# Value products of two key groups at a time become products of four, from one load of 128 partitions

**Profile.** The page is one execution under the profiler, slowest core; times in us unless marked ns, Lnnn a source line. Parts: engine busy times, 40 slices in busy tenths (PEclk is TensorE's granted clock), DMA queues, the critical chain, the costliest instruction groups (busy, mean ns, idle before and its releaser), DMA issues.

```text
span 1153.7 us, 15729 instructions
## 1 busy us (share of the span) xinstructions
PE 1090.8 (95%) x6619; PEld 860.2 (75%) x6619; DVE 492.8 (43%) x850; ACT 357.0 (31%) x745; POOL 208.4 (18%) x159
## 2 busy tenths in 40 slices
PE   6687887969999999999999999999999999999998
PEld 3565653457888888888888888888888888888887
DVE  5456764356334433443343335333533353335331
ACT  5345551142223222322232223232322242224210
POOL 4454421131111011201120112021203021102000
PEclk7668989979999999999999999999999999999999
DMA  8789938932020201010210022001100210000101
GB/s 231 186 216 248 258 100 313 428 135 73 1 73 1 74 1 73 9 65 1 73 51 23 1 73 74 1 1 73 73 1 1 74 73 1 1 1 28 46 37 55
DMA packets 17270, 93.55 MB, mean 81 GB/s; under 512 B 3120, under 2 KB 3504, under 8 KB 13104
## 3 DMA queue, kind: packets, MB, share of 16 engines
q1 hardware_dynamic: 16192, 77.87, 20.7%
q10 hardware_dynamic: 1008, 14.68, 3.8%
HBM read 87.82 MB, written 4.72 MB: 80 GB/s over the span
## 4 chain that ended last, share of the span: by engine, by line
PE 82%; DVE 2%; ACT 1%; issue 0%; DVEq 0%
PE banks L1289 23%; PE banks L1291 23%; PE banks L1290 23%; PE banks L1265 6%; PE banks L1194 1%; PE banks L1255 1%; PE banks L1256 1%; PE banks L1172 1%; PE banks L1184 1%; PE banks L1228 0%; DVE h_lo L980 0%; DVE hid_sum L887 0%; PE banks L1125 0%; ACT w_hi L665 0%; ACT h_hi L665 0%
## 5 line engine op out<-in xcount | busy, mean ns | idle before, releaser
L1289 PE MATMUL banks<-w_hi,h_hi 128*128 128x512 f32 x1152 | 455.3, 395 | 1.4 <-DVE acc L970 1.4
L1291 PE MATMUL banks<-w_hi,h_lo 128*128 128x512 f32 x1152 | 451.9, 392 | 0.0
L1290 PE MATMUL banks<-w_lo,h_hi 128*128 128x512 f32 x1152 | 449.4, 390 | 0.0
L954 DVE SCALAR_TENSOR_TENSOR h_lo<-banks,h_hi 128x512 fp32r<-128x512 f32 (+1 forms) x320 | 203.7, 638 | 486.5 <-ACT h_hi L690 486.3
L690 ACT ACTIVATE h_hi<-banks 128x512 fp32r<-128x512 f32 (+1 forms) x320 | 177.9, 556 | 590.1 <-PE banks L1265 590.1
L1291 PEld LDWEIGHTS banks<-w_hi,h_lo 128*128 128x128 f32 x1152 | 216.3, 188 | 51.8
L1289 PEld LDWEIGHTS banks<-w_hi,h_hi 128*128 128x128 f32 x1152 | 216.6, 188 | 48.1 <-DVE acc L970 1.9
L1290 PEld LDWEIGHTS banks<-w_lo,h_hi 128*128 128x128 f32 x1152 | 216.7, 188 | 47.7
L506 POOL TENSOR_TENSOR w_lo<-ring,w_hi 128x2048 fp32r<-128x2048 f32 x15 | 69.1, 4608 | 446.2 <-ACT w_hi L665 446.2
L1265 PE MATMUL banks<-cT,tst 128*128 128x512 f32 (+1 forms) x320 | 120.0, 377 | 1.3 <-DVE h_lo L954 1.3
L513 POOL TENSOR_TENSOR w_lo<-ring,w_hi 128x512 fp32r<-128x512 f32 x36 | 54.6, 1540 | 258.4 <-ACT w_hi L681 258.0
(11 more groups left out here) (145 smaller groups left out, 660.2 us busy)
## 6 DMA issues: line engine op xcount, KB each, us to landing
ring<-in_wts SPq DMA_DIRECT2D x25, 2048.0 KB, 8.2
ring<-in_wts ACTq DMA_DIRECT2D x7, 2048.0 KB, 12.8
vwin<-in_vwin SPq DMA_DIRECT2D x64, 96.0 KB, 6.5
qk<-in_q SPq DMA_DIRECT2D x16, 288.0 KB, 7.9
qk<-in_k SPq DMA_DIRECT2D x32, 144.0 KB, 9.3
vraw<-in_vpool SPq DMA_DIRECT2D x16, 288.0 KB
out<-acc SPq DMA_DIRECT2D x18, 256.0 KB, 2.0
mask<-in_mask SPq DMA_DIRECT2D x1, 96.0 KB, 2.8
```

Source lines behind the costliest of these rows:

```text
L954: e.scalar_tensor_tensor(out=h_lo[:, g % 2, f, 0:w], in0=z_bank(g, f)[:, 0:w], scalar=0.0, in1=h_hi[:, g % 2, f, 0:w], op0=ALU.max, op1=AL ...
L1289: e.matmul(b[:, :], h_hi[:, g % 2, f, tile], w2_hi[:, f, :], start=(f == 0), stop=False)
L1290: e.matmul(b[:, :], h_hi[:, g % 2, f, tile], w2_lo[:, f, :], start=False, stop=False)
L1291: got = e.matmul(b[:, :], h_lo[:, g % 2, f, tile], w2_hi[:, f, :], start=False, stop=(f == FT - 1))
```

**Timings so far.**

| What | Value |
|---|---|
| Time, median of 3 | 1166.43 us (1164.64 to 1166.64) |
| Profiled execution, its own time | 1155.51 us |
| Its span | 1153.7 us |
| PE busy | 1090.8 us (95%) |
| DVE busy | 492.8 us (43%) |
| ACT busy | 357.0 us (31%) |
| Value products, L1072, PE x768 | 33.1 us, 253 ns each |
| Turns of probabilities, L761, DVE x32 | 18.3 us, 573 ns each |
| Zero fills of `vwin`, L608, ACT x4 | 5.9 us, 1480 ns each |
| Value span loads, L408, x64 | 96.0 KB each, median 6.5 us to landing |

**Computes.**

```python
# q, k, v: (4 batches, 8 heads, 576 positions, 64)
out_d = sm_attn(q_d, k_d, v_d)          # on means over 4 positions
out_up = np.repeat(out_d, factor, axis=2)
mask = np.abs(pos[:, None] - pos[None, :]) < factor      # factor = 4
scores = np.where(mask, scale * np.matmul(q, k.transpose(0, 1, 3, 2)), -1000000000.0)
attn = np.exp(scores - np.max(scores, axis=-1, keepdims=True))
attn = attn / (np.sum(attn, axis=-1, keepdims=True) + 1e-09)
out_local = np.matmul(attn, v)
return (out_up + out_local).astype(np.float32)
# then a soft mixture of experts and a second one with Sinkhorn weights
```

**Modification.** The second room in `vwin` goes, and one transfer fills all 128 partitions. `plT` has room for four spans: each group of 32 partitions is turned into its own columns, and the other groups' columns are zeros. A product of 128 partitions then gives all four spans of a block, 96 columns. Blocks 0 to 2 go to one result bank, 3 to 5 to the other, and `combine` follows that split.

```diff
-    vwin = sb(attn, "vwin", [P, NVW, 2, NB, P])
+    vwin = sb(attn, "vwin", [P, NVW, NB, P])
-    plT = sb(attn, "plT", [P, NPT, 2 * NB, 2, BK])
+    plT = sb(attn, "plT", [P, NPT, 2 * NB, QUADS, BK])
...
-            for j in range(QUADS):
-                kk = slice(BK * j, BK * (j + 1))
-                e.dma_start(vwin[kk, m, j % 2, :, :], vwin_d[i, kk, :, :]).then_inc(vwin_in[m].sem, 16)
+            e.dma_start(vwin[:, m, :, :], vwin_d[i, :, :, :]).then_inc(vwin_in[m].sem, 16)
...
-        for half in range(2):
-            hh = slice(DH * half, DH * (half + 1))
-            e.activation(plT[hh, :, :, 1 - half, :],
-                         ones[hh, 0:BK].unsqueeze(1).unsqueeze(1).broadcast_to([DH, NPT, 2 * NB, BK]), ACT.Copy,
-                         scale=0.0).then_inc(v_zero.sem, 1)
-        for j in range(QUADS):
-            kk = slice(BK * j, BK * (j + 1))
-            e.activation(vwin[kk, :, 1 - j % 2, :, :].rearrange("p n b d -> p n (b d)"),
-                         ones[kk, 0:1].unsqueeze(2).broadcast_to([BK, NVW, NB * P]), ACT.Copy,
-                         scale=0.0).then_inc(v_zero.sem, 1)
+        e.activation(plT[:, :, :, :, :].rearrange("p n b j k -> p (n b) (j k)"),
+                     ones[:, :].unsqueeze(1).broadcast_to([P, NPT * 2 * NB, QUADS * BK]), ACT.Copy,
+                     scale=0.0).then_inc(plT_zero.sem, 1)
...
-            on.wait_ge(v_zero, 1)
-            for half in range(2):
-                hh = slice(DH * half, DH * (half + 1))
-                e.transpose(plT[hh, i % NPT, :, half, :], pl[hh, i % NPL, :, :]).then_inc(soft.sem, 1)
+            on.wait_ge(plT_zero, "zero")
+            for j in range(QUADS):
+                kk = slice(BK * j, BK * (j + 1))
+                e.transpose(plT[kk, i % NPT, :, j, :], pl[kk, i % NPL, :, :]).then_inc(soft.sem, 1)
...
-            for jb in range(2):
-                up_j = up[:, :].rearrange("p (jj jb g) -> p jj jb g", jj=2, jb=2)[:, :, jb, :]
-                out_j = xT[:, i % PPB, :].rearrange("p (jj jb c) -> p jj jb c", jj=2, jb=2)[:, :, jb, :]
+            for gb in range(2):
+                up_g = up[:, :].rearrange("p (j gb g) -> p j gb g", j=QUADS, gb=2)[:, :, gb, :]
+                out_g = xT[:, i % PPB, :].rearrange("p (j gb c) -> p j gb c", j=QUADS, gb=2)[:, :, gb, :]
...
             for g in range(NB):
-                for par in range(2):
-                    for hd in range(2):
-                        rr = slice(DH * hd, DH * (hd + 1))
-                        e.matmul(bank[MIXED[par]][rr, 0:2 * SQ].rearrange("p (jj c) -> p jj c", jj=2)[
-                            :, :, BQ * g:BQ * (g + 1)], vwin[:, i % NVW, par, g, rr],
-                            plT[:, i % NPT, NB * hd + g, :, 0:BQ], start=True, stop=True, tile_position=(0, DH * hd))
+                gb, at = g // (NB // 2), BQ * (g % (NB // 2))
+                for hd in range(2):
+                    rr = slice(DH * hd, DH * (hd + 1))
+                    e.matmul(bank[MIXED[gb]][rr, 0:2 * SQ].rearrange("p (j c) -> p j c", j=QUADS)[:, :, at:at + BQ],
+                             vwin[:, i % NVW, g, rr], plT[:, i % NPT, NB * hd + g, :, 0:BQ],
+                             start=True, stop=True, tile_position=(0, DH * hd))
```

More of the change, by code:

```diff
@@ L247, in program @@
     qk_in = [mark(f"qk{n}", [(i, a) for i in range(n, PAIRS, NQK) for a in range(3)], 16) for n in range(NQK)]
-    vwin_in = [mark(f"vwin{n}", [(i, j) for i in range(n, PAIRS, NVW) for j in range(QUADS)], 16) for n in range(NVW)]
+    vwin_in = [mark(f"vwin{n}", range(n, PAIRS, NVW), 16) for n in range(NVW)]
     vraw_in = [mark(f"vraw{n}", range(n, PAIRS, NVR), 16) for n in range(NVR)]
@@ L266, in program @@
     dmax = mark("pooled_max", [(i, n) for i in range(PAIRS) for n in ("max", "scaled")])
-    soft = mark("soft", [(i, n) for i in range(PAIRS) for n in ("sum", "eps", "rec", "prob", "turned0", "turned1")])
+    soft = mark("soft", [(i, n) for i in range(PAIRS) for n in ["sum", "eps", "rec", "prob"] + list(range(QUADS))])
     x_made = mark("x_made", [(i, jb) for i in range(PAIRS) for jb in range(2)])
@@ L272, in program @@
                               if b0 or kind != "cur"])
-    v_zero = mark("v_zero", range(QUADS + 2))
+    plT_zero = mark("plT_zero", ["zero"])
     dexp = mark("pooled_exp", range(PAIRS))
@@ L768, in combine @@
                 on.wait_ge(part_done, (i // PPB - 1, 1))
-            for jb in range(2):
-                up_j = up[:, :].rearrange("p (jj jb g) -> p jj jb g", jj=2, jb=2)[:, :, jb, :]
-                out_j = xT[:, i % PPB, :].rearrange("p (jj jb c) -> p jj jb c", jj=2, jb=2)[:, :, jb, :]
+            for gb in range(2):
+                up_g = up[:, :].rearrange("p (j gb g) -> p j gb g", j=QUADS, gb=2)[:, :, gb, :]
+                out_g = xT[:, i % PPB, :].rearrange("p (j gb c) -> p j gb c", j=QUADS, gb=2)[:, :, gb, :]
                 e.tensor_tensor(
-                    out_j.rearrange("p jj (g j) -> p jj g j", j=POOL),
-                    up_j.unsqueeze(3).broadcast_to([P, 2, SQ // POOL, POOL]),
-                    bank[MIXED[jb]][:, 0:2 * SQ].rearrange("p (jj g j) -> p jj g j", jj=2, j=POOL),
+                    out_g.rearrange("p j (g r) -> p j g r", r=POOL),
+                    up_g.unsqueeze(3).broadcast_to([P, QUADS, SQ // 2 // POOL, POOL]),
+                    bank[MIXED[gb]][:, 0:2 * SQ].rearrange("p (j g r) -> p j g r", j=QUADS, r=POOL),
                     ALU.add).then_inc(x_made.sem, 1)
@@ L1062, in values @@
         def values(i):
-            on.wait_ge(vwin_in[i % NVW], (i, QUADS - 1))
-            on.wait_ge(v_zero, QUADS + 1)
-            on.wait_ge(soft, (i, "turned1"))
+            on.wait_ge(vwin_in[i % NVW], i)
+            on.wait_ge(soft, (i, QUADS - 1))
             if i:
```

**After the run.** The kernel after the change takes 1153.1 us in the median of four runs (1152.49 to 1154.02), the kernel before 1165.54 us in the four beside it (1163.67 to 1166.64). The two spans that the first two profiles show, 1153.7 and 1151.4 us, differ by 2.3 us only, because the profiled execution of the kernel before (1155.51 us) is at the short end of what that kernel does: 27 later runs of it had a median of 1163.06 us, and the 26 of them in the chip's fast state lay between 1151.6 and 1167.24 us.

The account below looks back on a forecast made before the run. No single engine was taken to bound attention: loads pace middle rounds, a dependent loop late ones. TensorE's 3.5 us less against 1.5 us of turns nets 2 us, plus perhaps 0.5 us of fetch: 1164 us, between 1157 and 1170.

Parts of the forecast that it names:

- net gain of some 2 us: Whole kernel: 3.5 us less of TensorE against 1.5 us of added turns, net 2 us less.
- The middle rounds follow the loads, and the bytes of these stay the same.: Attention stage, 100 to 140 us: DMA engines busy 0.99 of the time, so loads pace rounds; bytes unchanged, no gain counted.
- One load instead of four should leave TensorE's waits for the value spans within 2 us of their 10.9 us.: TensorE's waits in attention: one load moves the same bytes as four, so the 10.9 us should stay within 2 us.
- A third of 8 to 12 us of TensorE time, 3.5 us, reaches the end.: Value products over 16 rounds: halving saves 8 to 12 us of TensorE; 3.5 us reaches the end, the rest becomes load waits.
- The 0.5 us for fewer matmul instructions to fetch: Instruction fetch for TensorE: fewer matmul instructions gain perhaps 0.5 us.
- The added turns cost 1.5 us in late rounds.: VectorE before the combine: 1.2 us more a round, 19 us in all; 0.4 us exposed in some four late rounds.
- the rival in which VectorE paces ten rounds for 1170 us: VectorE, busy 29.84 of 40 us, paces ten rounds, costing 0.5 to 0.8 us each: 1170 us; slower by over 0.2%: 0.24.
- Three of four issues are removed; I gave them nothing.: Issues of the value-span load: three of four go, counted as no gain.

**Why the prediction was wrong.**

The main cause of the gain is the load of the value spans: one transfer over 128 partitions in place of four over 32 neighbouring ones. With nothing but the four narrow loads put back, the kernel took 1164.58 us, 1.0033 of the kernel before (1.0006 to 1.0061), and the gain of the full change (0.9896, 1153.1 us) was gone. The forecast of 1164 us had given the load nothing, and its net gain of some 2 us was made of other terms.

- *The middle rounds follow the loads, and the bytes of these stay the same.* This is the step that failed: the forecast took the same bytes for the same time and put the change of the load at nothing. The runs showed some 11 us instead, the 1164.58 us with the narrow loads put back against the 1153.1 us of the full change (by the ratios, 1.0033 and 0.9896, it is 16 us). The bytes stay the same and the engines' time for them does not: on SyncE's queue they took 4.40 and 4.36 us per MB in two traces of the kernel before and 3.77 us after. GB/s in the first 100 us were 247 after, 248 with one load and the old products, 214 and 218 before, and 213 with the narrow loads put back. GB/s alone do not rank the kernels, though, as they depend on how far the rounds have come: 221 landed with narrow loads and the old products (1163.36 us), 226 with one wide load and three of 16 bytes behind it (1155.42 us).
- *One load instead of four should leave TensorE's waits for the value spans within 2 us of their 10.9 us.* It failed with the first. The waits were 10.9 us in both traces of before, 18.6 us with the narrow loads put back, and did not occur after; with one load and the old products one of 4.9 us was left. Waits for q and k were 18.3 us after, against 1.6 and 11.2 us before, so the wait list of one line was no measure of what a faster queue gives. TensorE's idle time up to the mixtures was even the same in all: 46.5 and 47.7 us before, 48.4 us after, while its busy time was 142.7 and 149.8 us before and 137.6 us after. With the narrow loads alone put back it was idle for 59.6 us. Executions of one kernel differ by 8 us, so single traces do not show how the gain of the medians divides between waits and busy time. The better reading was available: the DMA engines were busy 0.99 of the time between 100 and 140 us, and such a stage asks how efficient each transfer is, not only how many bytes it has.
- *A third of 8 to 12 us of TensorE time, 3.5 us, reaches the end.* The time of a new group was sized well (forecast 1.1 to 1.3 us a pair, measured 1.21 us at a granted clock of 1.00, 2.4 GHz). The group of before that it was taken from, 1.90 us, was not typical: others took 1.60 or 1.61 us at the higher clock and 2.80 us at the lower, where the new group took 1.21 and 2.19 us, so a pair saved 0.4 or 0.6 us, and all together 8.0 us (33.1 us before, 25.1 us after), the low end of the forecast. The effect on the end stays open. With 24 products of 48 columns again and all else as changed, the kernel took 1151.19 us, with a ratio of 0.9928 (0.9904 to 0.9951) that just overlaps that of the full change: 1.9 us shorter by the medians, some 3.7 us longer by the ratios. With narrow loads, the same edit to the products went with 1163.36 against 1164.58 us. So a gain by the halved products is not shown, and the 3.5 us of the forecast are not refuted; they are no main cause. The 0.5 us for fewer matmul instructions to fetch is shown by no run.
- *The added turns cost 1.5 us in late rounds.* VectorE's turns went from 18.3 to 36.4 us as forecast (1.2 us a pair). With load and products both put back and the turns left doubled, the time was 1163.36 us, 1.0002 of before (0.9979 to 1.0026), so their net cost, together with the shorter zero fill, is not seen; an interval of some 3 us to either side does not resolve 1.5 us. The same run speaks against the rival in which VectorE paces ten rounds for 1170 us.
- *Three of four issues are removed; I gave them nothing.* SyncE issues in order, and with one load it reached the first load of the third pair at 9.32 us instead of 11.24 us. What that is worth is not shown. That pair's scores started at 17.02 us after the change and at 21.22 and 18.91 us in two traces of before, but at 19.36 us with one load and the old products, and at 24.01 us with four loads of spread partitions, which were faster than the narrow ones.

A rival is that the runs differ by TensorE's granted clock. Up to the first expert product it was 0.79 after the change, 0.79 with the narrow loads put back, and 0.80 and 0.78 in two traces of before, so it does not separate the kernels.

Why four narrow loads are dear has a part that the runs show and one that they leave open. The first is which partitions a load covers. With four loads of 32 partitions each, but every fourth one instead of neighbours, the kernel took 1158.93 us, some 6 us under the narrow ones (ratios 0.9972, 0.9944 to 1.0000, and 1.0033, 1.0006 to 1.0061), though each issue was slower, 594 ns against 422 ns. The engines' mean time per MB on SyncE's queue, from its share and bytes in the first 140 us, was 4.14 to 4.40 us in the four traces with narrow loads (the kernel before twice, narrow loads put back alone, and put back with the old products), 3.90 us with spread ones, and 3.77 to 3.94 us in the three traces with one wide load. The spread loads also read every fourth row from DRAM, and no run parts that from where they write. The Trainium skill, "SBUF — State Buffer", section "Door 1: The DMA port swizzle", states that partitions 0 to 31 reach 8 of the 16 ports through which DMA writes, and all 128 reach 16; by the mapping given there, every fourth partition reaches all 16 too. These figures fit that; no run here counts ports. The other part is the number of loads. With one wide load and three of 16 bytes behind it, the time was 1155.42 us (0.9946, 0.9913 to 0.9978), 2.3 us above the full change in the medians, with intervals that just touch; two medians of the kernel before, 1160.04 and 1163.06 us, lie further apart, so a cost of the number is possible and not shown. The Trainium skill, "DMA: Bandwidth & Descriptors", section "Rules for kernel authors", advises one 128-partition transfer in place of two on disjoint halves; the runs agree for four quarters in place of one load, at some 11 us.

What stays open: how the 11 us divides between place, issue time and the small packets that end a load (768 fewer after the change, out of 16192). The spread loads change the place but lengthen the issue, and the loads of 16 bytes bring short issues and few packets.

**What to carry to other kernels.**

Where a stage's DMA share is near 0.9, price a change of a load by the engines' time per MB that the profile shows, and not by its bytes: the same 384 KB as one load over 128 partitions or as four over 32 neighbours changed this kernel by some 11 us. If pieces are needed, try them spread over the partitions (here some 6 us less than neighbours) and look at what the issue takes. And when a profiled execution is 10 us off the timed ones, take a second trace before comparing two of them; a landmark past the stage in question, such as the first expert product here, shows at once where the executions part.

**What the runs showed of the hardware that I had not expected.**

- The gap between loads of the same number of rows of 3072 bytes: 3.90 against 4.33 us of the engines' time per MB on the queue, by which partitions a load of 32 covers (and which rows it reads).
- An issue on SyncE took 253 ns for 16 bytes in one partition, 345 ns for 128 partitions, 422 ns for 32 neighbouring partitions and 594 ns for 32 spread ones (medians).
- A turn on VectorE took 570 ns for 32 partitions of 384 elements and 573 ns for 64.
- The kernel before varied from 1151.6 to 1167.24 us in 26 runs, and two of its executions had parted by 8.26 us at the end of attention and by no more after it. TensorE was busy for 142.66 and 149.78 us up to there with the same 2319 matmul records, at a granted clock of 0.80 and 0.78.
